# Channel operands read where they are made, first products added behind VectorE's sums, and the order of the token products

**Profiler page.** The page is one execution under the profiler, slowest core; times in us unless marked ns, Lnnn a source line. Parts: engine busy times, 40 slices in busy tenths (PEclk is TensorE's granted clock), DMA queues, the critical chain, the costliest instruction groups (busy, mean ns, idle before and its releaser), DMA issues.

```text
span 992.6 us, 17867 instructions
## 1 busy us (share of the span) xinstructions
PE 940.8 (95%) x6192; PEld 883.0 (89%) x6192; DVE 779.7 (79%) x1264; ACT 549.0 (55%) x1264; POOL 536.6 (54%) x568
## 2 busy tenths in 40 slices
PE   4999999999999989999999999999679999999998
PEld 3988888888888879999999999898679999999987
DVE  5888888888888869999999886353676677766775
ACT  3999999999999954354444443243332233222334
POOL 6787887877878337777777710047871022220222
PEclk9999999999999989999999999999899999999999
DMA  4223223332222112444455410739997684977313
GB/s 107 65 78 86 76 76 102 85 82 61 50 64 56 34 37 90 144 143 143 143 158 156 141 49 2 297 137 378 394 361 304 239 272 154 367 265 275 137 45 128
DMA packets 146730, 148.39 MB, mean 149 GB/s; under 512 B 67520, under 2 KB 123872, under 8 KB 146656
## 3 DMA queue, kind: packets, MB, share of 16 engines
q1 hardware_dynamic: 146368, 147.12, 44.9%
q10 hardware_dynamic: 288, 0.33, 0.1%
HBM read 104.08 MB, written 43.34 MB: 149 GB/s over the span
## 4 chain that ended last, share of the span: by engine, by line
PE 61%; ACT 17%; issue 11%; DVE 5%; POOL 4%; DMA 1%; SPq 0%; DVEq 0%; ACTq 0%; POOLq 0%
PE psum L939 15%; PE psum L941 14%; PE psum L940 14%; ACT probs L1208 5%; PE psum L927 5%; PE psum L907 4%; PE psum L889 4%; ACT pT_hi L1221 3%; ACT pT_whole L1221 3%; PE psum L921 2%; ACT qT L1191 2%; POOL u_prep L825 2%; PE psum L878 2%; ACT o_lo L1228 2%; POOL xT L838 1%
## 5 line engine op out<-in xcount | busy, mean ns | idle before, releaser
L838 POOL TENSOR_TENSOR xT<-xT,down_copy 128x768 f32<-128x768 f32 x27 | 58.7, 2202 | 183.9 <-ACT down_copy L1401 183.9
L907 PE MATMUL psum<-ident,probs 128*128 128x128 f32 x800 | 121.5, 277 | 5.0 <-ACT pT_whole L1221 5.0
L1474 DVE TENSOR_REDUCE neg_max<-psum 128x1 f32<-128x576 f32 (+1 forms) x160 | 119.8, 749 | 6.4 <-PE psum L889 4.9
L1208 ACT ACTIVATE probs<-psum,neg_max 128x576 f32<-128x576 f32 (+1 forms) x160 | 118.0, 737 | 6.3 <-DVE neg_max L1474 4.7
L907 PEld LDWEIGHTS psum<-ident,probs 128*128 128x128 f32 x800 | 96.0, 142 | 18.5 <-ACT pT_whole L1221 11.9
L889 PE MATMUL psum<-kT_hi,qT 128*128 128x288 f32 x320 | 102.3, 334 | 2.0 <-DVE kT_lo L1458 1.4
L939 PE MATMUL psum<-h_op,down_w 128*128 128x384 f32 x252 | 88.0, 349 | 9.9 <-DVE xT L1725 5.4
L939 PE MATMUL psum<-u_op,up_w 128*128 128x384 f32 x252 | 86.5, 343 | 10.4 <-ACT up_copy L1376 5.4
L889 PE MATMUL psum<-kT_lo,qT 128*128 128x288 f32 x320 | 91.9, 301 | 0.0
L1221 ACT ACTIVATE pT_hi<-psum 128x320 fp32r<-128x320 f32 (+1 forms) x192 | 83.8, 454 | 8.6 <-PE psum L907 6.2
L941 PE MATMUL psum<-h_op,down_w 128*128 128x384 f32 x252 | 85.3, 338 | 0.0
(11 more groups left out here) (165 smaller groups left out, 2929.8 us busy)
## 6 DMA issues: line engine op xcount, KB each, us to landing
u_op<-u_kept SPq DMA_DIRECT2D x63, 768.0 KB, 6.6
u_kept<-u_prep SPq DMA_DIRECT2D x21, 768.0 KB, 7.4
up_w<-up_w_kept SPq DMA_DIRECT2D x21, 512.0 KB, 8.1
down_w<-down_w_kept SPq DMA_DIRECT2D x21, 512.0 KB, 4.5
raw_piece<-in_moe_w_ch_dram SPq DMA_DIRECT2D x96, 64.0 KB, 2.6
up_w_kept<-piece_hi SPq DMA_DIRECT2D x12, 448.0 KB, 2.8
up_w_kept<-piece_lo SPq DMA_DIRECT2D x12, 448.0 KB, 3.7
down_w_kept<-piece_hi SPq DMA_DIRECT2D x12, 448.0 KB, 2.8
```

Of the source, the lines that this page charges most:

```text
L838: g.tensor_tensor(x, x, in_pairs(down_copy[:, :, :]), ALU.add).then_inc(first_added, 1)
L907: ins = t.transpose(bank[:, at:at + P], probs[i][:, tile, at_key:at_key + P], ident[:, :])
L1208: a.activation(probs[i][0:m, tile, :].rearrange("p (x n) -> p x n", x=2), score_banks[(NT * kk + tile) % 2][0:m, :, 0:HALF], ACT.Exp, bias ...
L1474: d_.tensor_reduce(neg_max[0:m, at:at + 1], score_banks[at][0:m, :, 0:HALF], AX.XY, ALU.max, negate=True).then_inc(maxed, 1)
```

**Starting point.**

- time, median of 3 runs: 993.88 us (991.77 to 995.59)
- profiled execution: time, span: 994.44 us, 992.6 us
- mean granted TensorE clock: 0.991 of full speed
- busy TensorE / VectorE / ScalarE / GpSimd: 940.8 / 779.7 / 549.0 / 536.6 us
- DMA: 16 engines' share of the span, moved: 44.9%, 147.12 MB (its largest queue)
- channel operands: stores, loads: 21 of 768 KB, 63 of 768 KB

**Reference program.**

```python
def _moe_ref(x, mu_k, mu_r, w_k, w_v, w_r):       # x: 4 x 576 x 512, from the attention
    x_prev = concatenate([zeros((B, 1, D)), x[:, :-1, :]], axis=1)
    xk = mu_k * x + (1.0 - mu_k) * x_prev
    xr = mu_r * x + (1.0 - mu_r) * x_prev
    k = maximum(xk @ w_k, 0.0)                    # w_k 512 x 1024
    v = k * k @ w_v                               # w_v 1024 x 512
    r = 1.0 / (1.0 + exp(-(xr @ w_r)))            # w_r 512 x 512
    return r * v

def _moe2_ref(x, w_tok1, w_tok2, w_ch1, w_ch2):
    xt = x.transpose(0, 2, 1)
    h = maximum(xt @ w_tok1, 0.0) @ w_tok2        # token products: 576 -> 256 -> 576
    u = x + h.transpose(0, 2, 1)
    h2 = maximum(u @ w_ch1, 0.0) @ w_ch2          # channel products: 512 -> 1536 -> 512
    return u + h2

def reference(...):
    # softmax attention with rotary positions, 4 x 8 heads, 576 tokens, head size 64
    x = _attn_ref(q, k, v)  ->  4 x 576 x 512
    x = _moe_ref(x, ...)
    return _moe2_ref(x, ...)
```

**Modification.**

- `up` waits for the split in SBUF at an operand's first use; the 21 operands are made straight in the ring, which has 8 buffers (5 in the last part), still stored to HBM, and loaded from there only for the second and third part (42 loads in place of 63). Buffers, weights and the output tiles are laid out anew for it.
- The loads of the first part's weights wait for the gate products of the last gated chunk, and no longer for its last value product and all of its gated output.
- GpSimd's three additions of the first down product come after VectorE's sums into the same block, in all steps but the last; VectorE waits for the step three earlier only.
- ScalarE's roundings of the second group stand elsewhere between its other work; VectorE takes the rests of the first two down operands after its last sum into the output.
- In the token stage the first halves of two token products (`A0 A1`) come ahead of the wait for the second half of the hidden block; the last transpose of the gated stage comes one product earlier.
- Turning the output tiles starts one product later in the last step.

```diff
-    TOKEN_ORDER = steps("T0 T1 G0 T2 G1 G2 T3 G3 G4 T4 G5 G6 G7")
+    TOKEN_ORDER = steps("T0 T1 A0 A1 G0 T2 G1 G2 T3 G3 G4 T4 G5 G6 G7")
...
     OPERAND = [0, 2, 4, 5, 1, 3, 6]
-    U_PREP, U_RING, H_RING = 3, 5, 3
+    U_RING, U_LAST, H_RING = 8, 5, 3
     PIECES = [(part, down, t, x) for part in range(PARTS) for down in range(2)
...
         raw_piece = [r("raw_piece1", [P, 4, P])]
-        r = Region(0, W_END)
-        up_w = r("up_w", [P, PRODUCTS, 2, WIDE], F32R)
-        down_w = r("down_w", [P, PRODUCTS, 2, WIDE], F32R)
-        u_prep = [r(f"u_prep{n}", [P, 2, KP, BLK], F32R) for n in range(U_PREP)]
-        u_t1, u_t2, u_t3 = (r(f"u_t{n}", [P, KP, BLK]) for n in (1, 2, 3))
-        u_op = [r(f"u_op{n}", [P, 2, KP, BLK], F32R) for n in range(2)]
-        r = Region(2 * FLOAT * PRODUCTS * 2 * WIDE, W_END)
-        y = [r(f"y{i}", [P, KD, 2 * BLK]) for i in range(2)]
+        W_DEAD = FLOAT * N_WKR * UNIT
+        w_slot = []
+        for at, n in ((0, 6), (FLOAT * N_WV * UNIT, 6), (W_DEAD, 2)):
+            r = Region(at, at + n * 2 * WIDE * FLOAT)
+            w_slot += [r(f"w_slot{len(w_slot) + x}", [P, 2, WIDE], F32R) for x in range(n)]
+        up_w, down_w = w_slot[0:PRODUCTS], w_slot[PRODUCTS:]
+        def y_pair(name):
+            return r(name, [P, KP, 2 * BLK])
+        r = Region(W_DEAD + 2 * 2 * WIDE * FLOAT, FLOAT * N_WV * UNIT)
+        u_t1, u_t2 = (r(f"u_t{n}", [P, KP, BLK]) for n in (1, 2))
         staged = [r("staged0", [P, DM])]
+        r = Region(W_DEAD + 2 * 2 * WIDE * FLOAT, FLOAT * N_WV * UNIT)
+        y = [[y_pair("y00")]]
+        r = Region(FLOAT * N_WV * UNIT + W_DEAD, W_END)
+        u_op = [r(f"u_op{n}", [P, 2, KP, BLK], F32R) for n in range(U_LAST)]
+        staged.append(r("staged1", [P, DM]))
         r = Region(W_END, TOKW_END)
...
         piece_s = r("piece_s", [P, 4, P])
-        r = Region(TOKW_END, STAGE_END + 2 * KP * BLK * FLOAT)
-        u_op += [r(f"u_op{n}", [P, 2, KP, BLK], F32R) for n in range(2, U_RING)]
+        r = Region(TOKW_END, END)
+        u_op += [r(f"u_op{n}", [P, 2, KP, BLK], F32R) for n in range(U_LAST, U_RING)]
+        u_t3 = r("u_t3", [P, KP, BLK])
         HIDDEN = r.at - base
+        r = Region(TOKW_END, HIDDEN)
+        y[0].append(y_pair("y01"))
+        y.append([y_pair("y10"), y_pair("y11")])
...
+        def u_slot(n):
+            last = (PARTS - 1) * KEEPS
+            return n % U_RING if n < last else (n - last) % U_LAST
+        OPS = range(STEPS * PRODUCTS)
+        u_before = [max([m for m in OPS[:n] if u_slot(m) == u_slot(n)], default=None) for n in OPS]
+        u_after = [min([m for m in OPS[n + 1:] if u_slot(m) == u_slot(n)], default=None) for n in OPS]
+        u_loads = [len([m for m in OPS[KEEPS:n + 1] if u_slot(m) == u_slot(n)]) for n in OPS]
+        u_stores = [len([m for m in OPS[:min(n + 1, KEEPS)] if u_slot(m) == u_slot(n)]) for n in OPS]
         def ring(n, size):
...
             def load_up_w(part, q):
-                sp.dma_start(up_w[:, q, :, :].bitcast(F32), w_kept[0][part, OPERAND[q], :, :, :]).then_inc(up_w_in[q], 16)
+                sp.dma_start(up_w[q][:, :, :].bitcast(F32), w_kept[0][part, OPERAND[q], :, :, :]).then_inc(up_w_in[q], 16)
             def load_down_w(part, q):
-                sp.dma_start(down_w[:, q, :, :].bitcast(F32), w_kept[1][part, OPERAND[q], :, :, :]).then_inc(down_w_in[q], 16)
+                sp.dma_start(down_w[q][:, :, :].bitcast(F32), w_kept[1][part, OPERAND[q], :, :, :]).then_inc(down_w_in[q], 16)
             def keep_u(n):
-                i, use = ring(n, U_PREP)
+                i = u_slot(n)
                 sp.wait_ge(u_lo_ready, n + 1)
-                sp.dma_start(u_kept[n // PRODUCTS, n % PRODUCTS, :, :, :], u_prep[i][:, :, :, :].rearrange("p a t n -> p a (t n)").bitcast(F32)).then_inc(u_op_kept[i], 16)
+                sp.dma_start(u_kept[n // PRODUCTS, n % PRODUCTS, :, :, :], u_op[i][:, :, :, :].rearrange("p a t n -> p a (t n)").bitcast(F32)).then_inc(u_op_kept[i], 16)
             def load_u(n):
-                i, use = ring(n, U_RING)
-                kept, times = ring(n % KEEPS, U_PREP)
-                if n >= U_RING:
-                    sp.wait_ge(up_product, (n - U_RING + 1) * FP)
-                sp.wait_ge(u_op_kept[kept], 16 * (times + 1))
+                i = u_slot(n)
+                sp.wait_ge(up_product, (u_before[n] + 1) * FP)
                 sp.dma_start(u_op[i][:, :, :, :].rearrange("p a t n -> p a (t n)").bitcast(F32), u_kept[n % KEEPS // PRODUCTS, n % PRODUCTS, :, :, :]).then_inc(u_op_in[i], 16)
             def store_out(m):
...
             sp.wait_ge(piece_kept, 32 * len(PIECES))
-            sp.wait_ge(v_ready, KD * CHUNKS)
-            sp.wait_ge(x_gated, KD * (CHUNKS + 1))
+            sp.wait_ge(r_ready, KD * CHUNKS)
             for q in range(PRODUCTS):
...
             for q in range(PRODUCTS):
+                if q == PRODUCTS - 2:
+                    sp.wait_ge(v_ready, KD * CHUNKS)
                 load_down_w(0, q)
-            for n in range(PRODUCTS):
+            for n in range(KEEPS):
                 keep_u(n)
-                if 0 < n <= U_RING:
-                    load_u(n - 1)
-            for n in range(U_RING, STEPS * PRODUCTS):
-                if n + 2 < KEEPS:
-                    keep_u(n + 2)
-                q, i = ring(n - U_RING, PRODUCTS)
+            for n in range(KEEPS - U_RING, KEEPS):
+                sp.wait_ge(u_op_kept[u_slot(n)], 16 * u_stores[n])
+            for m in OPS:
+                q, i = ring(m, PRODUCTS)
                 if q == 0 and i > GROUPS and i % GROUPS == 1:
...
                         load_down_w(i // GROUPS, x)
-                load_u(n)
+                if u_after[m] is not None and u_after[m] >= KEEPS:
+                    load_u(u_after[m])
                 if i % GROUPS == GROUPS - 1 and i + 1 < STEPS:
+                    sp.wait_ge(up_product, (m + 1) * FP)
                     load_up_w(i // GROUPS + 1, q)
...
             def rest_u(s, q):
-                op = u_prep[(s * PRODUCTS + q) % U_PREP]
+                op = u_op[u_slot(s * PRODUCTS + q)]
                 pool.wait_ge(u_hi_ready, s * PRODUCTS + q + 1)
...
             def add_first(j, n):
-                s = j % GROUPS
-                if n == 0:
+                half, k = ((0, 1), (1, 1), (1, 0))[n]
+                x = x_block(2 * (j % GROUPS) + half, k)
+                if n == (0 if j < STEPS - 1 else 2):
                     pool.wait_ge(down_first, (j + 1) * KP)
-                    if j < GROUPS:
-                        pool.wait_ge(u_lo_ready, PRODUCTS * (s + 1))
+                if j < STEPS - 1:
+                    if n == 0:
+                        pool.wait_ge(out21, j + 1)
+                    elif n == 1:
+                        pool.wait_ge(out22, (j + 1) * KP)
                     else:
-                        pool.wait_ge(out12, j - GROUPS + 1)
-                half, k = ((1, 0), (1, 1), (0, 1))[n]
-                x = x_block(2 * s + half, k)
+                        pool.wait_ge(out12, j + 1)
+                    if last_part(j):
+                        x = y_block(j, half, k)
+                elif n == 2:
+                    pool.wait_ge(out12, j - GROUPS + 1)
                 g.tensor_tensor(x, x, in_pairs(down_copy[:, :, :]), ALU.add).then_inc(first_added, 1)
...
             for j in range(STEPS):
-                for n in range(3):
+                for n in (range(3) if j < STEPS - 1 else (2, 1, 0)):
                     add_first(j, n)
...
                             turn_x(0, n)
-                if turning:
-                    turn_x(0, FULL)
+                    if turning and d == KD - 2:
+                        turn_x(0, FULL)
             def turn_x(b, n):
...
-            def token_2(b, n):
+            def token_2(b, n, first, end):
                 d, x = n // 2, n % 2
-                pe.wait_ge(u_added, b * (2 * KD) + (n + 1))
-                for a in range(KT):
+                if first == 0:
+                    pe.wait_ge(u_added, b * (2 * KD) + (n + 1))
+                for a in range(first, end):
                     if n == 0:
...
                                 wt2_hi[:, a, x * HALF:(x + 1) * HALF], wt2_lo[:, a, x * HALF:(x + 1) * HALF]), a == 0, a == KT - 1)
-                ins.then_inc(t2_ready, 1)
+                if end == KT:
+                    ins.then_inc(t2_ready, 1)
             def token(b, more):
                 for what, n in TOKEN_ORDER:
-                    if what == "G":
-                        token_2(b, n)
-                    elif more:
+                    if what == "A":
+                        token_2(b, n, 0, 1)
+                    elif what == "G":
+                        token_2(b, n, 1 if n < 2 else 0, KT)
+                    elif what == "T" and more:
                         turn_x(b + 1, n)
             def up(i, q, turning=False):
-                n, use = ring(i * PRODUCTS + q, U_RING)
+                op = i * PRODUCTS + q
```

(81 more changed lines are left out.)

**Estimate beforehand.** TensorE was taken to bound the kernel nearly everywhere, but the making of operands at the channel stage's start. Terms of 14, about 2 and perhaps 2 us made 18 us off 993.9: 976 us, range 967 to 985 us.

**Effect.** Faster: a run takes 0.95% less time than it did.

The changed kernel takes 985.92 us, median of 7 runs (980.23 to 986.27), against 993.88 us (991.77 to 996.12, 7 runs) before: a ratio of the means (984.64 and 994.09 us) of 0.9905, 95% interval 0.9882 to 0.9928.

A forecast was written before the change was run, and what follows sets the result against it.

The forecast's parts named there:

- The additions behind VectorE's sums: Channel stage: GpSimd's additions moved behind VectorE's sums give perhaps 2 of the 5.4 us waited for those sums.
- the start of the channel stage: From 678 us to down(0)'s end: the making of operands bounds there, not TensorE; 14 of 24 us come back.
- 10 us left over: Start of the channel stage: some 10 us of idle remain, with ScalarE's copies still behind roundings of the operand groups.
- near 719 us: Start of the channel stage: third operand group complete near 719 us, at some 22 us a group.
- 1.52 and 1.85 us: Start of the channel stage: GpSimd's time for a sum, 1.52 us, and for a rest, 1.85 us.
- the strongest way to the other side: ScalarE's order, roundings awaiting a free ring buffer: stalls both engines over 24 us, about 1000 us; chance of slower 0.03.
- The token halves brought forward and the earlier transpose: Token halves ahead of a wait and the transpose one product earlier: together give about 2 us.

**Why the prediction was right in direction and too large.**

The forecast was 976 us, 967 to 985 us. The change made the kernel faster, from 993.88 to 985.92 us by the medians: 8.0 of the 18 us forecast, and 0.9 us above the range (the mean of the runs, 984.6 us, lies just inside it).

**The main cause of the measured gain** is that GpSimd's three additions of a step no longer run beside VectorE's fullest stretch. The channel stage has nine steps with an `up` and a `down` each, numbered from 0. The six repeated steps (from up(2) to up(8)) went from 186.1 to 177.8 us in the profiles. With the additions alone put back the six steps took 186.0 us and the kernel 990.32 us. With the additions left in their new place and three scratch additions, for which nobody waits, in the old one, the six steps took 182.4 us: so at least 4.6 of the 8.3 us are the slowing of VectorE by GpSimd's work, and not a wait for its results. The two kinds of VectorE's rests (the low parts of down's split operands) that ran beside the additions took 1498 and 1266 ns before, 953 and 948 ns after.

**The additions behind VectorE's sums were to give perhaps 2 of the 5.4 us that TensorE waited for VectorE**: wrong in size, 8.3 us, and in the mechanism. The prediction took the additions as a wait, found VectorE's queue full anyway, and left little to win. The queue was full because its instructions were slowed; a list of waits doesn't show that, the durations of one instruction form do (0.95 to 2.2 us in the same six steps). Of the 5.4 us 4.5 lay in the six steps, where TensorE's idle time, 5.0 us in all, went to nothing; its busy time also shrank there, from 181.1 to 177.8 us for the same 1010 matmuls at the same granted clock of 1.00, so a matmul that is held seems to count as busy.

**At the start of the channel stage 14 of 24 us were to come back**, with 10 us left over: this step failed. From the last rounding of the token stage to up(2) the kernel took 71.8 us before and 69.1 us after, 2.6 us less. First, 24 us were not there to be won. They were counted from 678 us, but TensorE had token products until up(0) began at 683.95 us. From there to the start of up(2), at 747.01 us, it took 63.1 us; three unbroken products are 44.4 us, at the 14.8 us each that the repeated steps show, so 18.7 us were late.

Second, 16.4 us and not 10 are late after the change (60.8 us from up(0) to up(2)). The remaining wait was named rightly: ScalarE's copy of down(0)'s first product stands behind its roundings of the third group of operands. But the copy came at 725.5 us and not near 719 us, and TensorE stood for 8.5 us at one go; GpSimd ended the group's last rest at 730.3 us, and not near 719 us. Its sums and rests took up to 2.56 us there in place of the 1.52 and 1.85 us that the forecast counted with, beside a VectorE that was busy 9.83 of 10 us; and GpSimd had waited 4.6 us for a rounding of the second group, which now stands behind the copy of up(0)'s first product. Behind the 8.5 us the granted clock was 0.55 over 720 to 730 us, and the chain's matmuls took 0.32 us each, the lower level of 1.2 GHz, until 731.3 us. That is no new cost, though: the mean clock of this stretch was 0.93 before and after.

With ScalarE's copy and its roundings of the next down operands placed ahead of the last roundings of the third group, the stretch took 61.6 us and the kernel 977.96 us. Of the 7.5 us won TensorE's idle time is 6.5 us, its busy time for the same 308 matmuls 1.0 us. So ScalarE's program order held back 7.5 us, but the 10 us that the forecast left were put down to it, and 9.0 us were still late without it (53.4 us from up(0) to up(2)).

**ScalarE's program order, with roundings that wait for TensorE to free a buffer, was the strongest way to the other side (1000 us)**: the right place, too high a price, and not by that wait. The roundings of this stretch waited for GpSimd's sums (9.9 us the longest), and the order cost about 7.5 us.

**The token halves brought forward and the earlier transpose were to give about 2 us**: the size fits. From the first transposes of the last gated chunk (611.04 us before, 609.86 us after) to the last token rounding the profiled kernels took 65.5 and 63.5 us. No run had these two parts alone.

**What the prediction didn't see** is the end: it priced nothing there. down(8) follows down(7) without an `up` between, so additions that trail down(7) fall into VectorE's and ScalarE's work for down(8). The end grew from 58.3 to 60.4 us; with the additions ahead in the last step but one as well it took 57.8 us and the kernel 978.96 us.

So the total came near the range with its two main terms the wrong way round: the term of 14 us gave 2.6, the term of 2 us gave 8.3. That the second made up for part of the first was luck.

What stays open: five of the seven runs of the changed kernel lie at 985.6 to 986.3 us, with a mean granted clock of 0.987, and the two quicker ones, 982.46 and 980.23 us, had 0.989 and 0.993. Only the one of 982.46 us was profiled, with a clock of 1.00 over its end. Two other kernels whose additions trail there as well had 0.93 and 0.95 over their end, and ends longer by 1.7 and 0.6 us. A clock that falls after the idle at the end may be a part of the 3.5 us between the median and the profiled run, but no profile of the changed kernel shows it. So of the 7 us between the medians of the changed kernel and of the one with the additions ahead in its last two steps, only the 2.6 us of the end are shown to be the edit's. Nor was it tried what of the 9.0 us that are left at the start of the channel stage GpSimd's work sets, be it as a wait or by slowing VectorE.

**What to carry to other kernels.**

An engine that only helps can cost most by where it runs: compare the duration of one instruction form with and without it beside, and move the helper's work to where the other engine has time, rather than count waits. When a transfer or a buffer is taken out of a chain, read the program order of each engine on it: what stands behind the slow work in that order waits next, and the clock can fall behind a long wait. Before counting what idle time can be won, find the first and last instruction of the stretch on the bounding engine: what it is busy with there can't be won. Look at the last repetition by itself if the steps overlap.

**What the runs showed of the hardware.**

- GpSimd and VectorE slow each other where VectorE reads two operands from SBUF. The first rest of a step that follows them took 2.04 us beside GpSimd's additions and 0.96 us without; a sum with one operand in PSUM, of the same 128x768 size, took 0.95 us in both. Of the kernel before:
```profile
827.26 2.04 DVE L1709 TENSOR_TENSOR h_op<-r,h_op 128x768 fp32r<-128x768 f32 x1 [0.33 <-ACT h_op L1394]
829.22 0.95 DVE L1744 TENSOR_TENSOR xT<-psum,xT 128x768 f32<-128x768 f32 x1
```
and of the kernel after:
```profile
818.88 0.96 DVE L1756 TENSOR_TENSOR h_op<-r,h_op 128x768 fp32r<-128x768 f32 x1 [0.33 <-ACT h_op L1437]
819.76 0.95 DVE L1796 TENSOR_TENSOR xT<-psum,xT 128x768 f32<-128x768 f32 x1
```
The Trainium skill says so in "GPSIMD Engine Reference", section Specifications: the SBUF interfaces are shared with VectorE, with contention for instructions with two SBUF inputs (or in a 2-port mode). These rows agree with it.
- It goes both ways: rests on GpSimd of the same size took 1.84 us at 714.41 us of the changed kernel, with VectorE idle or reading from PSUM, and 2.54 us at 698.87 us, beside VectorE instructions with two operands in SBUF, which took 2.42 and 2.58 us.
- In and after 8.5 us without work TensorE's granted clock was 0.61 from 720 to 725 us and 0.50 from 725 to 730 us, and matmuls of 384 columns followed each other at 0.32 us in place of 0.17 to 0.18 us. The Trainium skill, "TensorE: Matmul & The Clock Gate", part 1, tells of these two levels, 1.2 and 2.4 GHz, set by how busy the engine has been; the trace agrees.
